# First batch's value sums on 32 array columns, and two products of unit 1 ahead of P6 of unit 0

**Profiler page.** One profiled execution on the slowest core, in us unless ns is written; L12 is line 12 of the kernel. 1 busy time (PEld: TensorE's weight loads), 2 busy tenths in 40 slices (PEclk: granted clock), 3 DMA queues, 4 the chain that ended last, 5 costly groups with the idle time before them and its releaser, 6 DMA issues.

```text
span 603.2 us, 10590 instructions
## 1 busy us (share of the span) xinstructions
PE 582.3 (97%) x3924; PEld 539.0 (89%) x3924; DVE 454.1 (75%) x900; ACT 363.5 (60%) x734; POOL 82.4 (14%) x80
## 2 busy tenths in 40 slices
PE   4988999999999999999999999999999999999997
PEld 3666899999899999999999999998878899998886
DVE  5569887777486568888685668998998579979833
ACT  4796888888744456665545456665655456655522
POOL 3660322333300002222300000000000000000000
PEclk9999999999999999999999999999999999999999
DMA  9984642352122102223222112321111323012212
GB/s 331 239 310 130 160 145 85 122 160 76 48 71 69 36 35 71 71 71 122 88 62 62 52 36 70 122 89 53 53 53 52 141 70 123 2 36 74 66 53 104
DMA packets 31470, 57.50 MB, mean 95 GB/s; under 512 B 3196, under 2 KB 6012, under 8 KB 31420
## 3 DMA queue, kind: packets, MB, share of 16 engines
q1 hardware_dynamic: 31420, 56.83, 29.3%
HBM read 52.23 MB, written 3.15 MB: 92 GB/s over the span
## 4 chain that ended last, share of the span: by engine, by line
PE 85%; DVE 8%; ACT 3%; issue 2%; DMA 1%; POOLq 0%; POOL 0%; SPq 0%; DVEq 0%; ACTq 0%
PE ps L612 46%; PE ps L758 18%; PE ps L724 15%; PE ps L602 2%; PE ps L580 1%; DVE hid_lo L1267 1%; PE ps L528 1%; PE ps L559 1%; PE ps L573 1%; DVE x_lo L1200 1%; DMA k_raw<-k_t_dram 1%; DVE rel L1273 1%; DVE h L1276 1%; ACT prob_s L875 1%; DVE t_late L1193 1%
## 5 line engine op out<-in xcount | busy, mean ns | idle before, releaser
L612 PE MATMUL ps<-x_hi,w_hi 128*128 128x384 f32 x560 | 190.3, 340 | 3.8 <-DVE part L1244 1.3
L612 PE MATMUL ps<-x_lo,w_hi 128*128 128x384 f32 x560 | 187.5, 335 | 0.0
L612 PE MATMUL ps<-x_hi,w_lo 128*128 128x384 f32 x560 | 187.4, 335 | 0.0
L612 PEld LDWEIGHTS ps<-x_hi,w_hi 128*128 128x128 f32 x560 | 105.1, 188 | 8.6 <-issue 3.6
L612 PEld LDWEIGHTS ps<-x_hi,w_lo 128*128 128x128 f32 x560 | 105.2, 188 | 0.1
L612 PEld LDWEIGHTS ps<-x_lo,w_hi 128*128 128x128 f32 x560 | 105.1, 188 | 0.0
L995 ACT ACTIVATE wout_hi<-wout_raw 128x512 fp32r<-128x512 f32 x56 | 35.3, 631 | 95.1 <-PE ps L758 52.0
L758 PE MATMUL ps<-wout_hi,hid_hi 128*128 128x512 f32 x192 | 74.8, 390 | 0.8 <-DVE wout_lo L1261 0.8
L758 PE MATMUL ps<-wout_hi,hid_lo 128*128 128x512 f32 x192 | 75.2, 392 | 0.1
L758 PE MATMUL ps<-wout_lo,hid_hi 128*128 128x512 f32 x192 | 74.8, 390 | 0.0
L1261 DVE TENSOR_TENSOR wout_lo<-wout_raw,wout_hi 128x512 fp32r<-128x512 f32 x56 | 38.6, 689 | 42.2 <-ACT wout_hi L995 41.9
(11 more groups left out here) (123 smaller groups left out, 906.8 us busy)
## 6 DMA issues: line engine op xcount, KB each, us to landing
w_raw<-w_dram SPq DMA_DIRECT2D x80, 256.0 KB, 2.9
wout_raw<-w_dram SPq DMA_DIRECT2D x56, 256.0 KB, 2.6
out_dram<-y_out SPq DMA_DIRECT2D x12, 256.0 KB, 2.1
v_s<-v_rows_dram SPq DMA_DIRECT2D x6, 384.0 KB, 11.9
v_a<-v_rows_dram SPq DMA_DIRECT2D x6, 384.0 KB, 3.7
v_tok_a<-v_rows_dram SPq DMA_DIRECT2D x3, 512.0 KB, 7.7
k_raw_b<-k_t_dram SPq DMA_DIRECT2D x3, 512.0 KB, 8.2
v_tok_b<-v_rows_dram SPq DMA_DIRECT2D x3, 512.0 KB, 10.7
```

What stands on the lines that cost most here:

```text
L612: last = nc.tensor.matmul(dst, lhs, rhs, start=start and kk == 0 and i == 0, stop=kk == 1 and i == 2, skip_group_check=not start)
```

**Old kernel.**

| | before |
|---|---|
| median of 3 runs | 605.43 us |
| the three runs | 605.43, 604.85, 607.74 us |
| profiled execution, its own time | 605.03 us |
| its span in the profile | 603.2 us |
| TensorE busy | 582.3 us (97%) |
| DVE busy | 454.1 us (75%) |
| ACT busy | 363.5 us (60%) |
| POOL busy | 82.4 us (14%) |
| granted TensorE clock | 1.00 |

**Computes.**

```python
# attention: B, H, S, D = 2, 8, 768, 64; block 32, window 16
k_sum = k.reshape(B, H, nb, block, D).max(axis=3)
v_sum = v.reshape(B, H, nb, block, D).mean(axis=3)        # 24 rows per head
a = softmax([masked local scores, scores against k_sum + log(block)])
x = a @ concatenate([v, v_sum])                            # (1536, 512)
# first gated layer, d_ff 1536
x = (silu(x @ w_gate) * (x @ w_val)) @ w_out
# second layer, d_ff 2048
h = x @ w_in
g = where(h >= 1, h, where(h <= -1, 0, (h + 1) ** 2 / 4))
out = g @ w2_out
```

**Change tried.** The batch 0 sums are computed in one group of 24 matmuls after the scores and transposes of step 3, each on 32 array columns and 128 columns wide, and four of them fill four bands of 32 partitions. DVE copies the four bands side by side into `v_sum`, in four copies of 32x128; its copy straight into `v_s` is gone, and the first sums' DMA covers tiles 0 to 3. The loads are ordered anew: the placing DMAs stand ahead of `load_v(2)`, `load_q(5)`, `load_v(3)`, `load_w(1)`. Values and copies out of tiles 4 to 7 stand at other steps. P1 and P2 of unit 1 come directly after those of unit 0; the copies, `w_lo_a(1)`, `c11(0)` and the parts of x follow that order.

```diff
-VALUES_AT = {7: (0, 1), 8: (2, 3), 9: (4, 5), 11: (6, 7)}
-SUMS_WITH = {2: (0, 1), 3: (2, 3), 4: (4, 5)}
-SUMS_AT = ((2, 4), (4, 8), (8, TILES))
+VALUES_AT = {7: (0, 1), 8: (2, 3), 9: (4,), 10: (5, 6), 11: (7,)}
+COPY_WITH = {8: 0, 9: 1, 11: 2}
+SUMS_AT = ((0, 4), (4, 8), (8, TILES))
+QUARTER = DM // 4
...
             load_v(1)
-            load_q(5)
-            load_v(2)
-            load_w(1)
-            load_v(3)
             place_first_sums(0)
             place_first_sums(1)
             place_first_sums(2)
+            load_v(2)
+            load_q(5)
+            load_v(3)
+            load_w(1)
             load_v(4)
+            load_k_raw(1, 0)
             load_v(5)
-            for c in range(3):
-                load_k_raw(1, c)
+            load_k_raw(1, 1)
+            load_k_raw(1, 2)
...
-            def first_value_sums(i):
-                if i == 0:
-                    pe.wait_ge(sel_ready, 1)
-                if i % 2 == 0:
-                    pe.wait_ge(v_tok_loaded[0][i // 2], 16)
-                c0 = SEL0 - WIN - i * (P // BLOCK)
-                last = nc.tensor.matmul(v_sum_ps[0][:], sel[:, c0:c0 + P], v_tok_a[:, i], start=i == 0, stop=i == VCH - 1)
-                if i == VCH - 1:
-                    last.then_inc(v_sum_done, 1)
+            def first_value_sums():
+                pe.wait_ge(sel_ready, 1)
+                for i in range(VCH):
+                    if i % 2 == 0:
+                        pe.wait_ge(v_tok_loaded[0][i // 2], 16)
+                    c0 = SEL0 - i * (P // BLOCK)
+                    for j in range(4):
+                        last = nc.tensor.matmul(v_sum_ps[0][BLOCK * j:BLOCK * j + BLOCK, 0:QUARTER], sel[:, c0:c0 + BLOCK],
+                                                v_tok_a[:, i, j * QUARTER:(j + 1) * QUARTER],
+                                                start=i == 0, stop=i == VCH - 1)
+                last.then_inc(v_sum_done, 1)
...
-                for i in SUMS_WITH.get(s, ()):
-                    first_value_sums(i)
+                if s == 3:
+                    first_value_sums()
...
             p1(0)
             p2(0)
+            p1(1)
+            p2(1)
...
                     p6(u)
-                    if late and r == 0:
-                        p1(1)
-                        p2(1)
...  (ACT)
             x_part_hi(0, X_B22)
+            p1_copy(0)
             x_part_hi(0, X_T2)
-            p1_copy(0)
             x_part_hi(0, X_T1)
+            p1_copy(1)
             copy_late_sums()
...
                     if late:
-                        if r == 0:
-                            x_part_hi(0, X_T4)
...
                             w_hi_s(u + 1)
+                        if r == 0:
+                            x_part_hi(0, X_T4)
...  (DVE)
-                nc.vector.tensor_copy(v_sum[WIN:], v_sum_ps[0][WIN:, :]).then_inc(v_sum_ready, 1)
-                nc.vector.tensor_copy(v_s[WIN:, 0:2], v_sum_ps[0][WIN:, :].unsqueeze(1).to_broadcast([P - WIN, 2, DM])
-                                      ).then_inc(v_pair_sums, 1)
+                for j in range(4):
+                    last = nc.vector.tensor_copy(v_sum[WIN:, j * QUARTER:(j + 1) * QUARTER],
+                                                 v_sum_ps[0][BLOCK * j:BLOCK * j + BLOCK, 0:QUARTER])
+                last.then_inc(v_sum_ready, 1)
...
-                if s == 4:
+                if s == 3:
                     place_v_sum()
...
             key_maxima(1, 1)
+            w_lo_a(1)
             x_sum(0, 0)
             x_sum(0, 1)
-            w_lo_a(1)
+            c11(0)
             x_part_lo(0, X_T2)
+            x_part_lo(0, X_T1)
             x_sum(0, 2)
-            x_part_lo(0, X_T1)
-            c11(0)
             key_maxima(1, 2)
             x_part_lo(0, X_T3)
             x_sum(0, 3)
+            x_part_lo(0, X_B22)
             x_part_lo(0, X_T4)
-            x_part_lo(0, X_B22)
```

More of the change, by code:

```diff
@@ L253, in build @@
         v_first_loaded = [sem(f"v_first_loaded{j}") for j in range(FIRST)]
-        v_pair_sums = sem("v_pair_sums")
         v_first_sums = [sem(f"v_first_sums{j}") for j in range(len(SUMS_AT))]
@@ L349, in x_count @@
         def x_count(k, m):
-            return 7 * k + m + 1
+            return {X_B22: 6, X_T4: 7}[m] if k == 0 and m in (X_B22, X_T4) else 7 * k + m + 1
         def t_count(k, i):
@@ L588, in values @@
                     pe.wait_ge(v_first_loaded[pr] if pr < FIRST else v_late_loaded[pr % 2], v_count(pr))
-                    if s == 0:
-                        pe.wait_ge(v_pair_sums, 1)
                     for j, (c0, _) in enumerate(SUMS_AT):
@@ L942, in part_free @@
                     if k:
-                        act.wait_ge(x_lo_ready, x_count(k, X_B22))
+                        act.wait_ge(x_lo_ready, 7 * k + 7)
                     elif r:
@@ L1064, in _ @@
                     if u:
-                        p1_copy(u)
+                        if u > 1:
+                            p1_copy(u)
                         if late and r >= 2 and is_gate(u):
@@ L1307, in _ @@
             for s in range(LAST_A):
-                if s - 1 in VALUES_AT:
-                    first_copy_out(VALUES_AT[s - 1][0] // 2)
+                if s in COPY_WITH:
+                    first_copy_out(COPY_WITH[s])
                 mask_scores(s)
```

**Effect.** About level: a run takes 0.32% less time than it did.

| | before | after |
|---|---|---|
| median of 22 runs each | 606.91 us | 604.95 us |
| lowest, highest | 603.92, 608.99 | 603.67, 606.62 |
| ratio, with its 95% interval | | 0.9968 (0.9955 to 0.9980) |
| profiled execution, its own time | 605.03 us | 604.22 us |
| its span | 603.2 us | 602.4 us |

The change makes the kernel 2.0 us faster, half of the 3.9 us forecast. The two profiled executions lie 0.8 us apart.

The account below looks back on a forecast made before the run. The prediction took ACT to pass on the gain in the first 60 us, capped by its idle time. 3.3 us there plus 0.6 us from the products' order made 3.9 us, so 601.5 us, range 599.3 to 604.3.

Parts of the forecast that it names:

- The sums, shed by TensorE: Batch 0's sums, first 60 us: 7.5 us fall to about 2.3 us, so TensorE sheds 5.2 us.
- a case that the forecast had named at 603.5 us: Start of the kernel: if only the slow pace lasts through the sums, about 603.5 us remain; no separate chance given.
- What ACT passes on, 3.3 us: Between 15 and 25 us: ACT passes the gain on, capped by its 4.3 us of idling; 3.3 us won.
- The step that failed: Final sum: 3.3 us through ACT plus 0.6 us from the moved products counted as 3.9 us off the time.
- The products' order, 0.6 us: P1 and P2 of unit 1 moved forward, T4's high part behind the weights: 0.6 of 2.2 us of waits won.
- The strongest way to no gain: Loads behind placing DMAs land late; normalisation and values stall 3 to 5 us: about 605.5 us; within 0.5% had 0.28.

**Why the prediction missed.**

The forecast was 601.5 us (599.3 to 604.3), 3.9 us under the median of three runs. Measured were 604.95 us, 2.0 us under the median of 22. Of the 3.45 us between forecast and time, 1.5 us are the base, which three runs gave too low, and 2.0 us are gain that did not come. The main cause, in the profiled execution, is that the time won by the cheaper sums was there and was given back: TensorE stopped 2.23 us for its next block of instructions, which came by DMA among the loads, and then ran 7 us at half clock.

Tiles are the 12 of batch 0's attention. P1 of unit 0 is the first dense product behind them. The placing DMAs are the three that put the sums beside the value rows.

**The sums, shed by TensorE.** Forecast: 7.5 us become about 2.3 us, by the 1.50 us of batch 1's sums and some slow pace. Measured: 1.52 us in the profiled execution. The mechanism was right; the size depends on the execution. The same group took 1.52 us in four of the traces with the change and 2.53 to 2.79 us in the four others, a case that the forecast had named at 603.5 us, and the first two of the old matmuls took 3.78, 3.14 and 1.99 us in three traces of the same code:

```profile
12.36 1.99 PE L527 MATMUL ps<-v_tok_a,sel 128*128 128x512 f32 x4
```

That row is from the kernel before with 2 MB of loads left out, which begin only behind it. TensorE starts each execution at half the pace and goes over to the full one somewhere between 12 and 21 us, and the granted clock column has 1.00 there all the same. The execution of the kernel before that was profiled left it late (16 us), that of the changed kernel early (12.8 us), so part of the lead read from these two is luck.

**What ACT passes on, 3.3 us.** Forecast: ACT's idle time of 4.3 us between 15 and 25 us caps the gain, and 3.3 us of it are won. At tile 8's transposes the changed kernel was 3.62 us ahead, and ACT was busy 9.67 of 10 us from 20 to 30 us. The mechanism was right up to that place. The size has the luck just named in it: in a trace of the changed kernel with only the later products put back, the group of sums took 2.53 us and tile 5's transposes came 1.64 us later (27.18 and 25.54 us).

**The step that failed** is the one that then put this 3.3 us into the sum as if whatever is won by tile 8 reached the end. From tile 8 to tile 9 2.24 us were lost in TensorE's stop, and 0.94 us more up to the first dense product in a stretch at 1.2 GHz: 3.62 - 2.24 - 0.94 = 0.44 us of lead. That the stop is a wait for instructions is shown by its place. A stop stood behind 470 to 472 matmul records in the kernel before, in the changed kernel and in six variants, and one behind 596 or 597 in the changed kernel. When 24 tiny matmuls at the start moved the code by 48 records, that one left the transposes of tile 9 and stopped TensorE in tile 11's scores, again behind 597 records. And each of these ten stops ended 2.2 to 2.8 us after the transfer of a block of instructions. The page before had the sign: an idle time of 1.06 us named "issue" in the middle of a tile's scores, where no semaphore is waited for, with the DMA share at 1.02.

That the loads make the block late is shown by leaving them out. With the value rows of tiles 4 to 11, two of the placing DMAs and two thirds of batch 1's early loads left out, so that little else was in the queues, the longest stop was 0.71 us. The kernel before then took 603.99 us, the changed kernel 602.38 us (it still fell to half clock), and the changed kernel with the code shifted 600.44 us. The last was granted the full clock from 20 us on and was 3.55 us faster than the kernel before with the same loads, near the 3.9 us forecast; the kernel before was not run with the shift, so this is no clean measure of the change. With all loads the shift made the changed kernel 2.2 us slower (607.16 us).

**The products' order, 0.6 us.** Forecast: 0.6 us of 2.2 us of waits, as DVE is the busier engine. Measured: the stretch from P1 of unit 0 took 13.67 us and not 13.95, with and without the change to the sums: 0.28 us. With this part undone the kernel took 604.87 us, which can't be told from 604.95. The mechanism was right (the wait for ACT's part went, that for x_lo grew from 0.9 to 1.9 us), the term was twice too large.

**The strongest way to no gain.** Forecast: loads behind the placing DMAs land late, and normalisation and values stall by 3 to 5 us. The data did land late, POOL waited 0.84 us for unit 1's weights and DVE 1.3 us for keys, but neither held TensorE. What came late was the code. Putting the loads back ahead of the placing DMAs was no remedy: 612.62 us, since tile 0's value products then waited 6.61 us for the placed sums, which landed 11.1 us after their issue. The load order that looked like a risk was what the rest of the change needs.

**The base.** The three runs before had a median of 605.43 us, 22 runs one of 606.91 us. The kernel before varied with its clock: of 29 runs, 9 with a mean granted clock of 0.999 or more had a median of 605.65 us, and 20 below it 607.82 us. Of the changed kernel's 22 runs 21 were below 0.999, with a median of 605.00 us. So where the changed kernel almost always meets the half clock, the kernel before did in two executions of three, and among executions that met it the two lie 2.8 us apart. That fits a half clock that eats part of the gain; it was not tested by itself.

**Left open.** The split of the lost gain between stop and clock holds for the profiled execution; over all runs only the sum is measured, and in the trace of the changed kernel with only the later products put back TensorE stopped 2.25 us at record 471 and not at 596. Why the shifted code with little traffic kept the full clock is not known: its waits for ACT were 0.75 and 1.23 us, those of the unshifted one 0.69 and 1.22 us, and two other variants with waits of 0.69 and 1.22 us kept the full pace too. The shift also changes when TensorE is busy in the first 5 us.

**What to carry to other kernels.**

A gain in an early stage full of loads reaches the end only if TensorE's instructions keep up. Look for idle time named "issue" in the middle of a run of like instructions, count the records up to it, and see whether it stands at the same record in two versions. The name alone is not enough: waits for the placed sums (6.61, 3.16 and 1.82 us) were named so too. When an on-chip copy is replaced by a DMA, everything queued ahead of that DMA becomes part of the wait for it. And where a profile and the next differ by a microsecond or two, compare the granted clock of the stretch first, and the duration of a few like rows in the first 20 us, where the clock column may not show the slow pace.

**What the runs showed of the hardware.**

- Blocks of 0.02 MB of instructions came one per some 250 TensorE instructions. With the DMA share near 1.0 their lateness showed as stops of 0.88 to 2.93 us; with little traffic the longest at these records was 0.71 us. TensorE went on 2.2 to 2.8 us after the block's transfer in all ten stops.
- The Trainium skill, "Runtime: NRT & Kernel Launch", section "Instruction fetch mechanics", has the block size, and calls the cost of crossing one mostly hidden; under these loads it wasn't.
- The SBUF to SBUF DMAs of 256 KB that place the sums landed, in the kernels with the change, after 3.7 to 5.2 us when issued at 17.9 us into a DMA share of 0.45 (18 to 20 us), 7.6 to 8.8 us with 0.5 MB more ahead, and 11.0 to 11.4 us with 1.5 MB more ahead. In the kernel before (one of the three is of 128 KB there), with these 1.5 MB ahead, they took 3.3 to 4.2 us when issued from 22.8 us on (share 0.70 from 22 to 24 us), and 8.0 to 9.0 us from 21.1 us on in the variant with 2 MB of later loads left out (share 1.11): what counts is what is still under way.
- TensorE's granted clock fell to 0.50 (1.2 GHz) after 3.05 us without a matmul, and in another kernel after waits of 0.69 and 1.22 us with work between; in a third with waits of 0.75 and 1.23 us it stayed at 1.00. The Trainium skill, "TensorE: Matmul & The Clock Gate", section "What's actually happening", has these two levels in its table of states; the traces agree (1.05 us a step against 0.59).
- Six fp32 matmuls of 512 columns on all array columns took 7.54 us by their rows, the first two at half the pace, so three times 1.88 = 5.64 us at full pace. 24 of 128 columns on four bands of 32 array columns, which is as many columns in all, took 1.52 us: the bands overlap.
- The slow pace at the start ended somewhere between 12 and 21 us, at different times in different executions, with the granted clock column at 1.00 throughout.
